# A routed mixture-of-experts kernel: expert 0's first places from four chunks instead of five, and one weight load issued earlier

## The chip, the cores and the metric

The kernel runs on one core of one Trainium2 chip. The time is the device time of one launch in microseconds (us); the kernel before has a median of 726.81 us over three runs (726.71 to 728.81). The engines are TensorE (PE, matrix products), VectorE (DVE), ScalarE (ACT), GpSimd (POOL) and SyncE (SP), which here only issues transfers. Each runs its own instructions in order and waits on semaphores for the others.

## The reference

An attention stage gives 2304 rows of 512 numbers. Two dense products, their elementwise product and a third and fourth product follow, and then a layer of eight experts, of which each row uses the one with the highest logit:

```python
x = attn_out.transpose(0, 2, 1, 3).reshape(2304, 512)
x = ((x @ w1) * (x @ w2)) @ w3 @ w_out            # "x2" in the kernel
logits = x @ w_gate                               # 8 experts
expert_idx = np.argmax(logits, axis=1)
gate_w = softmax(logits)[row, expert_idx]
for e in range(8):
    xe = x[expert_idx == e]
    out[expert_idx == e] = gate_w * (np.maximum(xe @ w1[e], 0) @ w2[e])
```

With the inputs that the reference draws, its own argmax sends 198 of the first 1536 rows to expert 0, 254 of the first 1920, and 296 of all 2304. All eight experts together get 296, 312, 212, 231, 358, 236, 341 and 318 rows.

## The kernel before

**Stages.** Attention runs over 16 pairs of heads and fills `x_t`. The dense layers then run over six chunks (`NC_` is 6) of 384 rows (`C`), three tiles of 128 rows each (`M3`). For a chunk, `products` makes the two products of eight column blocks `f` (PE, L818), ACT copies one of them (L1136), DVE multiplies (L1420), ACT and DVE split the product into a high and a low part (L1140, L1275), and `x2_tile` (L825) multiplies it with the folded third weight. Every matrix product of full precision is made of three products of parts (`PARTS`). ACT copies the finished tiles to `x2_sb` (L1145) and SP stores them to the DRAM table `x_rows` (L426).

**Routing.** While chunk c+1 is in `products`, DVE makes chunk c's logits (L1427), picks the expert (`choose_top`), the gate factor (`choose_gate`) and each row's place in its expert's list (`entries`); PE adds up how many earlier rows went to each expert (`ranks`). POOL writes row number and gate factor to those places of the DRAM table `expert_lists` by indirect transfers (`list_chunk`, L595). So the lists trail the products by one chunk.

**The last chunk.** There is no chunk behind the last one to hide its routing. The kernel therefore begins expert 0 before the lists are whole. Its first 256 places (`EARLY`, two tiles) come from the lists as they stand after five of the six chunks. As many places as are then still empty among these 256 are passed over: `seen_sum(32, ...)` on PE gives the number of rows so far (L875), DVE makes `bump` from it (L1544 to L1546) and adds it to the list position, so that the rows of the last chunk land behind place 256. SP reads the 256 entries (L443), POOL clears the two tiles `xg` and gathers the rows into them (L614, L617), PE transposes them (`to_columns`, L883), and ACT and DVE split them into `x_s` (L1196, L1275). Meanwhile PE makes the last chunk's three x2 tiles; the logits of its tiles 1 and 2 are made by PE (`x2_columns` L862, `x2_logits` L868), those of tile 0 by DVE.

**Expert 0.** `hidden_tile` (L891) makes the hidden layer of the 256 places in eight column blocks; ACT and DVE split each block (L1201, L1536) and also split expert 0's second weights (L1160, L1275), and between them DVE routes the last chunk. `result_part` (L899) makes the results of the two tiles. Before its last block PE transposes the third tile, which POOL gathers once all lists are written (L606); its 128 places go through `hidden_tile` and `result_part` by themselves. Then come experts 1 to 7, each with a width of 384, 320 or 256 places by its count (`by_count`); POOL scatters the results to `out` (L631). Places above 384 of an expert are done at the end in blocks of 128 (`overflow_loop`).

**Order.** All orders are written out by hand: each engine's block in the code is its queue. SP's queue around the last chunk is: expert 0's two weights (`load_e1(0)`, `load_e2(0)`, lines 432 and 435, 2 MB each), the 256 entries, the last chunk's x2 rows, the late entries, expert 1's entries, expert 1's two weights. `xg` of tiles 0 and 1 lies behind the weights' buffers in the memory of `x_t`, which is free once the last chunk is split (`s_x`).

Of the kernel before, what the change touches and what calls it, by code (L numbers as in the profile page):

```python
# [27 lines left out]
ALU = mybir.AluOpType  # L28
# [33 lines left out]
def attention_moe_kernel(nc, qk, v, vwin, w1, w2, w3t, wo, wg_rows, wgt, ew1, ew2, out):  # L62
# [7 lines left out]
    N, D = out.shape  # L70
# [3 lines left out]
    E_, _, FF = ew1.shape  # L74
    KD, KF, KFF = D // P, F // P, FF // P
# [12 lines left out]
    C = 384  # L88
    M3 = C // P
    NC_ = N // C  # L90
# [11 lines left out]
    EARLY_M = 2  # L102
    EARLY = EARLY_M * P
# [57 lines left out]
    xg = [at(f"xg{m}", [P, D], F32, (FO + 32768, FO + 34816, FIX + 4096)[m]) for m in range(M3)]  # L161
# [58 lines left out]
    with ExitStack() as ctx:  # L220
# [76 lines left out]
        s_oout, s_odone = sem("s_oout"), sem("s_odone")  # L297


        SEEN_AT = (NC_ - 1) * (M3 * E_ + 15)  # L300

        block = ctx.enter_context(nc.Block())

# [25 lines left out]
        def _(sp):  # L329
# [93 lines left out]
            def store_x2(c):  # L423
                for m in range(M3):
                    sp.wait_ge(s_x2free, c * M3 + m + M3 + 1)
                    sp.dma_start(x2_d[bass.ds(c * C + m * P, P), :], x2_sb[m][:]).then_inc(s_stored[m], 16)  # L426
# [4 lines left out]
            def load_e1(e):  # L431
                sp.dma_start(e1_raw[:], ew1[e].rearrange("(k p) f -> p k f", p=P)).then_inc(s_e1raw, 16)
# [8 lines left out]
            def load_first(m0, m1):  # L441
                for dst, done in ((entry_g, s_eg), (entry_y, s_ey)):
                    sp.dma_start(dst[:, m0:m1], lists[m0 * P:m1 * P, :].rearrange("(m p) c -> p m c", p=P)  # L443
                                 ).then_inc(done, 16)

            sp.wait_ge(s_x, NC_ * KD)
            load_e1(0)
            load_e2(0)
            sp.wait_ge(s_listed, 16 * (NC_ - 1) * M3)
            load_first(0, EARLY_M)  # L450
            store_x2(NC_ - 1)
            sp.wait_ge(s_listed, 16 * NC_ * M3)
            load_first(EARLY_M, M3)
            for m in range(M3):
                sp.wait_ge(s_xg[m], 16)
            load_entries(1, entry_g, s_eg)
            sp.wait_ge(s_e1, KD)
            load_e1(1)
            sp.wait_ge(s_e2, KFF)
            load_e2(1)  # L460
            with sp.Fori(1, E_ - 1) as e:
# [30 lines left out]
        def _(po):  # L492
# [98 lines left out]
            def list_chunk(c):  # L591
                po.wait_ge(s_entry, c + 1)
                settled(po)
                for m in range(M3):
                    nc.gpsimd.indirect_dma_start(  # L595
                        out=lists, out_offset=bass.IndirectOffsetOnAxis(ap=slot[:, m:m + 1], axis=0),
                        in_=entry[:, m, :], in_offset=None).then_inc(s_listed, 16)
                po.wait_ge(s_listed, c * 16 * M3 + 16 * M3)
                nc.gpsimd.sem_inc(s_entryfree, 1)

            nc.gpsimd.sem_inc(s_entryfree, 1)
            with po.Fori(0, NC_ - 1) as c:
                list_chunk(c)

            def gather(m):
# [3 lines left out]
                ).then_inc(s_xg[m], 16)  # L609

            for m in range(M3):
                po.wait_ge(s_stored[m], 16 * (NC_ - 1) + 16)
            for m in range(EARLY_M):
                chain.link(nc.gpsimd.memset(xg[m][:], 0.0))  # L614
            po.wait_ge(s_eg, 16)
            for m in range(EARLY_M):
                nc.gpsimd.indirect_dma_start(  # L617
                    out=xg[m][:], out_offset=None, in_=x2_d[0:N - C, :],
                    in_offset=bass.IndirectOffsetOnAxis(ap=entry_g[:, m, 0:1], axis=0),
                    bounds_check=N - C - 1, oob_is_err=False).then_inc(s_xg[m], 16)  # L620
            list_chunk(NC_ - 1)
            for m in range(M3):
                po.wait_ge(s_stored[m], 16 * NC_ + 16)
            po.wait_ge(s_eg, 32)
# [54 lines left out]
        def _(pe):  # L679
# [125 lines left out]
            pe.wait_ge(s_wlo, NP1)  # L805
            pe.wait_ge(s_w2lo, KD)

            def products(c):

                for f in range(KF):  # L810
                    pe.wait_ge(s_abfree, c * KF + f + 1)
                    for w in range(2):
                        for k in range(KD):
                            if f == 0 and w == 0:
                                pe.wait_ge(s_x, c * KD + k + 1)
                            for n, (s, r) in enumerate(PARTS):
                                col = (w * KD + k) * F + f * P
                                mm = nc.tensor.matmul(ps[:, 2 * (f % 2) + w, 0:C], w_s[:, s, col:col + P],  # L818
                                                      x_s[:, r, k, :], start=(k == 0 and n == 0),
                                                      stop=(k == KD - 1 and n == 2))  # L820
                    mm.then_inc(s_ab, 1)
# [50 lines left out]
            def seen_sum(col, done, chunks):  # L872
                for m in chunks:
                    nc.tensor.matmul(ps[:, 7, col:col + E_], ones[:], chosen[:, m, :], start=(m == 0), stop=False)
                nc.tensor.matmul(ps[:, 7, col:col + E_], ones[:], seen[:], start=not chunks, stop=True).then_inc(done, 1)  # L875
# [3 lines left out]
            def to_columns(e, tiles=range(M3)):  # L879
                for m in tiles:  # L880
                    pe.wait_ge(s_xg[m], e * 16 + 16)
                    for k in range(KD):
                        tr = nc.tensor.transpose(ps[:, T_BANK[m], P * k:P * (k + 1)], xg[m][:, P * k:P * (k + 1)],  # L883
                                                 ident[:])
                    tr.then_inc(s_t, 1)
# [17 lines left out]


            LAST = NC_ - 1
            products(LAST)
            for m in range(M3):
                pe.wait_ge(s_x2free, LAST * M3 + m + 1)
            ranks(LAST - 1)
            for f in range(KF):  # L910
                pe.wait_ge(s_p, LAST * KF + f + 3)
                x2_tile(f, 0)
            pe.wait_ge(s_entry, LAST)
            pe.wait_ge(s_route, SEEN_AT)
            seen_sum(32, s_sofar, ())
            for f in range(KF):
                x2_tile(f, 1)
            pe.wait_ge(s_abfree, NC_ * KF + 2)
            for f in range(KF):
                x2_tile(f, 2)  # L920
                if f == 3:
                    x2_columns(0, 1)
                if f == 5:
                    to_columns(0, range(EARLY_M))
            pe.wait_ge(s_wg, 32)
            x2_logits(0, 1)
            pe.wait_ge(s_e1, KD)
# [88 lines left out]
        def _(act):  # L1016
# [125 lines left out]
            def copy_x2(c, m):  # L1142
                act.wait_ge(s_x2, c * M3 + m + 1)
                act.wait_ge(s_stored[m], c * 16 + 16)
                copy(x2_sb[m][:], ps[:, 4 + m, :]).then_inc(s_x2free, 1)  # L1145
# [47 lines left out]
            def tokens_hi(e, tiles=range(M3)):  # L1193
                for m in tiles:
                    act.wait_ge(s_t, e * M3 + m + 1)
                    copy(x_s[:, HI, :, P * m:P * (m + 1)], ps[:, (2, 3, 7)[m], :].rearrange("p (k t) -> p k t", k=KD)  # L1196
                         ).then_inc(s_thi, 1)
# [19 lines left out]
            act.wait_ge(s_p, NC_ * KF + 2)  # L1217
            e1_hi(0)
            copy_x2(LAST, 0)
            copy_x2(LAST, 1)  # L1220
            x2_columns(0)
            tokens_hi(0, range(EARLY_M))
            copy_x2(LAST, 2)
            for f in range(KFF):
                hidden_hi(0, f, 0, EARLY)
# [44 lines left out]
        def _(dve):  # L1270
# [155 lines left out]
            def logit(m, e):  # L1426
                return nc.vector.tensor_tensor_reduce(  # L1427
                    out=junk[:], in0=x2_sb[m][:], in1=wg[:, e, :], scale=1.0, scalar=0.0,
                    op0=ALU.mult, op1=ALU.add, accum_out=logits[:, m, e:e + 1])
# [74 lines left out]
            with dve.Fori(1, NC_ - 1) as c:  # L1504
                chain.enter(c - 1, per)
                chunk(c)
                chain.leave(NC_ - 2)
            LAST = NC_ - 1
            PER_F = M3 * E_ // (KF - 2)
            turns = [(m, e) for e in range(E_) for m in range(M3)]  # L1510
            for m in range(M3):
                dve.wait_ge(s_x2free, LAST * M3 + m + 1)
            for f in range(KF):
                product(LAST, f)
                if f:
                    product_lo(LAST, f - 1)
                for m, e in turns[f * PER_F:(f + 1) * PER_F]:
                    chain.link(logit(m, e))
                if f == KF - 2:
                    choose_top(LAST - 1)  # L1520
            product_lo(LAST, KF - 1)
            choose_gate(LAST - 1)
            entries(LAST - 1)
            assert chain.turn * chain.per + chain.before + chain.steps == SEEN_AT
            e1_lo(0)

            def tokens_lo(e, tiles=range(M3)):
                for m in tiles:
                    dve.wait_ge(s_thi, e * M3 + m + 1)
                    cols = slice(P * m, P * (m + 1))  # L1530
                    lo(x_s[:, LO, :, cols], ps[:, (2, 3, 7)[m], :].rearrange("p (k t) -> p k t", k=KD),
                       x_s[:, HI, :, cols]).then_inc(s_tlo, 1)
# [4 lines left out]
                    h_s[:, HI, f, c0:c0 + width].bitcast(F32), ALU.max, ALU.subtract).then_inc(s_hfree, 1)  # L1537

            nc.vector.sem_inc(s_hfree, 2)
            dve.wait_ge(s_x2free, NC_ * M3 + 1)  # L1540
            for e in range(E_):
                chain.link(logit(0, e))
            dve.wait_ge(s_sofar, 1)
            chain.link(ts(bump[:], ps[:, 7, 32:33], -1.0, float(EARLY), ALU.mult, ALU.add))  # L1544
            chain.link(ts(bump[:], bump[:], 0.0, None, ALU.max))
            chain.link(tt(list_at[:, 0:1], list_at[:, 0:1], bump[:], ALU.add))  # L1546
            tokens_lo(0, range(EARLY_M))
            for n in range(2):
                dve.wait_ge(s_logit, n + 1)
                nc.vector.tensor_copy(logits[:, 1 + n, :], ps[:, 5 + n, 0:E_]).then_inc(s_lgfree, 1)  # L1550
# [98 lines left out]
```

## Time and profile before

| what | value |
|---|---|
| median of three runs | 726.81 us |
| the profiled execution | 728.08 us, span of the core 726.3 us |
| PE busy | 689.8 us (95% of the span) |
| DVE, ACT, POOL busy | 399.8, 271.3, 168.4 us |
| granted TensorE clock, mean | 0.976 of full |
| DMA | 84.00 MB, mean 116 GB/s |

PE is busy in all but a few slices of the page. Busy includes work at the half clock, so a full slice may still be a slow one: the row PEclk tells them apart. Rows of a timeline show the idle time before an instruction in brackets, with what ended it. The profiled execution is 1.27 us above the median of the runs, and its span is 1.78 us under its own time.

### The profile page before, as it was taken

Reading aid. Unit: us, or ns where it says so; the run is one execution under the profiler, and the core shown is the slowest. Engines: PE = TensorE matmul, PEld = TensorE weight load, DVE = VectorE, ACT = ScalarE, POOL = GpSimd, SP = SyncE. Lnnn points to the kernel's source line nnn. Section 1 sums busy time; section 2 is a strip of 40 time slices with the busy share of each in tenths; the row PEclk is TensorE's granted clock in tenths of the full one; section 3 lists DMA queues with packets and bytes.
Section 4 is the critical chain, followed back from the end, with each engine's and each line's share of the span. In section 5 each row is a group of like instructions: output and inputs, shape, how many; then the busy total and the mean of one; then the engine's idle time right before and its main releaser. Section 6 shows DMA issues by size and latency. Waiting matters only on the chain.

```text
span 726.3 us, 16237 instructions
## 1 busy us (share of the span) xinstructions
PE 689.8 (95%) x6093; PEld 618.6 (85%) x6094; DVE 399.8 (55%) x952; ACT 271.3 (37%) x600; POOL 168.4 (23%) x181
## 2 busy tenths in 40 slices
PE   5999999889999999999999999889999999999993
PEld 3777777689899899899998997779989999989882
DVE  6667776552237457377276487333647556356250
ACT  5455655621221213112112213324446555456220
POOL 3777776240000100100100103021321330321101
PEclk9999999979999999999999999799999999999997
DMA  9977876830010020300100800107466567365300
GB/s 269 230 212 231 226 193 178 223 126 1 1 45 1 10 34 0 40 4 0 44 0 0 259 18 29 45 15 276 132 224 233 164 228 241 116 240 187 115 16 23
DMA packets 44953, 84.00 MB, mean 116 GB/s; under 512 B 10830, under 2 KB 19024, under 8 KB 44784
## 3 DMA queue, kind: packets, MB, share of 16 engines
q1 hardware_dynamic: 40416, 72.26, 33.3%
q0 software_dynamic: 4496, 11.18, 4.8%
q8 instruction: 27, 0.44, 0.3%
q14 instruction: 14, 0.11, 0.0%
HBM read 73.83 MB, written 11.18 MB: 117 GB/s over the span
## 4 chain that ended last, share of the span: by engine, by line
PE 85%; DMA 5%; DVE 4%; issue 2%; POOL 1%; ACT 1%; SPq 0%; DVEq 0%; POOLq 0%
PE ps L818 28%; PE ps L891 14%; PE ps L899 14%; PE ps L825 12%; PE ps L686 6%; PE ps L749 3%; DMA xg<-x_rows,entry_g 2%; PE ps L711 2%; PE ps L728 2%; PE ps L701 1%; PE ps L732 1%; DVE w_s L1275 1%; PE ps L883 1%; PE ps L761 1%; DMA entry_g<-expert_lists 1%
## 5 line engine op out<-in xcount | busy, mean ns | idle before, releaser
L818 PE MATMUL ps<-x_s,w_s 128*128 128x384 f32 x1152 | 202.6, 336 | 2.2 <-DVE x_s L1275 2.2
L818 PEld LDWEIGHTS ps<-x_s,w_s 128*128 128x128 f32 x1152 | 201.6, 189 | 3.0 <-issue 2.6
L891 PE MATMUL ps<-x_s,w_s 128*128 128x256 f32 (+3 forms) x864 | 122.2, 302 | 1.9 <-DVE w_s L1275 1.0
L891 PEld LDWEIGHTS ps<-x_s,w_s 128*128 128x128 f32 x864 | 120.4, 192 | 3.4 <-issue 1.4
L899 PE MATMUL ps<-w_s,h_s 128*128 128x512 f32 x504 | 116.8, 391 | 0.0
L899 PEld LDWEIGHTS ps<-w_s,h_s 128*128 128x128 f32 x504 | 93.9, 188 | 19.1
L825 PE MATMUL ps<-w3o_s,h_s 128*128 128x512 f32 x432 | 102.1, 395 | 0.0
L825 PEld LDWEIGHTS ps<-w3o_s,h_s 128*128 128x128 f32 x432 | 81.2, 190 | 16.5
L1420 DVE TENSOR_TENSOR p_sb<-a_sb,ps 128x384 f32<-128x384 f32 x48 | 26.6, 554 | 117.7 <-ACT a_sb L1136 115.4
L1427 DVE CUSTOM_DVE_ANT_0 junk<-x_sb,wg 128x512 f32<-128x512 f32 x128 | 88.2, 689 | 4.1 <-DVE logits L1427 1.3
L595 POOL DMA_INDIRECT expert_lists<-entry,slot x18 | 20.6, 1145 | 294.3 <-DVE slot L1463 290.7
L1275 DVE TENSOR_TENSOR w_s<-e_raw,w_s 128x512 fp32r<-128x512 f32 (+1 forms) x96 | 81.3, 868 | 11.1 <-ACT w_s L1154 7.5
L1136 ACT COPY a_sb<-ps 128x384 f32<-128x384 f32 x48 | 23.1, 482 | 165.8 <-PE ps L818 165.8
L1536 DVE SCALAR_TENSOR_TENSOR h_s<-ps,h_s 128x256 fp32r<-128x256 f32 (+3 forms) x72 | 32.7, 454 | 88.2 <-ACT h_s L1201 88.1
L686 PE MATMUL ps<-w_s,w_s 128*128 128x512 f32 x192 | 50.7, 413 | 7.6 <-DVE w_s L1275 7.4
L1201 ACT ACTIVATE h_s<-ps 128x256 fp32r<-128x256 f32 (+3 forms) x72 | 29.4, 408 | 62.6 <-PE ps L891 62.6
L606 POOL DMA_INDIRECT xg<-x_rows,entry_g x22 | 22.6, 1026 | 122.9 <-DMA entry_g<-expert_lists 118.6
L686 PEld LDWEIGHTS ps<-w_s,w_s 128*128 128x128 f32 x192 | 35.5, 193 | 16.8 <-DVE w_s L1275 8.3
L631 POOL DMA_INDIRECT out<-y_sb,entry_y x24 | 25.7, 1069 | 64.6 <-ACT y_sb L1205 59.1
L1160 ACT CAST w_s<-e_raw 128x512 fp32r<-128x512 f32 x64 | 39.2, 612 | 0.0
L1205 ACT ACTIVATE y_sb<-ps,entry_y 128x512 f32<-128x512 f32 x24 | 16.1, 689 | 53.9 <-PE ps L899 53.9
L1154 ACT CAST w_s<-e_raw 128x1024 fp32r<-128x1024 f32 x32 | 31.2, 1052 | 7.9 <-DMA e_raw<-in_ew 7.1
(141 smaller groups left out, 661.4 us busy)
## 6 DMA issues: line engine op xcount, KB each, us to landing
e_raw<-in_ew SPq DMA_DIRECT2D x16, 2048.0 KB, 8.3
qk_b<-in_qk SPq DMA_DIRECT2D x16, 582.0 KB, 4.4
v_b<-in_v SPq DMA_DIRECT2D x16, 288.0 KB
x_rows<-x_sb SPq DMA_DIRECT2D x18, 256.0 KB, 4.5
w_r<-in_w3t SPq DMA_DIRECT2D x16, 256.0 KB, 3.0
vw_b<-in_vwin SPq DMA_DIRECT2D x16, 240.0 KB, 3.5
vw_b<-in_vwin SPq DMA_DIRECT2D x16, 192.0 KB, 4.0
w_r<-in_wo SPq DMA_DIRECT2D x8, 256.0 KB, 5.9
```

What stands on the lines that cost most here:

```text
L686: mm = nc.tensor.matmul(ps[:, bank, :], w3_s[q][:, s, k - HK * part, :], w_s[:, r, W2 + D * k:W2 + D * (k + 1)], start=(k == 0 and n == 0) ...
L818: mm = nc.tensor.matmul(ps[:, 2 * (f % 2) + w, 0:C], w_s[:, s, col:col + P], x_s[:, r, k, :], start=(k == 0 and n == 0), stop=(k == KD - 1 ...
L825: mm = nc.tensor.matmul(ps[:, 4 + m, :], h_s[:, s, f, P * m:P * (m + 1)], w3o_s[:, r, f, :], start=(f == 0 and n == 0), stop=(f == KF - 1 ...
L891: mm = nc.tensor.matmul(ps[:, f % 2, 0:width], w_s[:, s, k * FF + f * P:k * FF + (f + 1) * P], x_s[:, r, k, c0:c0 + width], start=(k == 0 ...
L899: mm = nc.tensor.matmul(ps[:, 4 + m, :], h_s[:, s, f, P * m:P * (m + 1)], w_s[:, r, col:col + D], start=(f == 0 and n == 0), stop=(f == KF ...
L1154: copy(w_s[:, HI, k * FF:(k + 1) * FF], e1_raw[:, k]).then_inc(s_e1hi, 1)
L1160: copy(w_s[:, HI, col:col + D], e2_raw[:, f]).then_inc(s_e2hi, 1)
L1201: scaled(h_s[:, HI, f, c0:c0 + width], ps[:, f % 2, 0:width], ACT.Relu).then_inc(s_hhi, 1)
L1275: return tt(o, whole, hi.bitcast(F32), ALU.subtract)
L1420: tt(p_sb[f % 2][:], a_sb[f % 2][:], ps[:, 2 * (f % 2) + 1, 0:C], ALU.mult).then_inc(s_abfree, 1)
L1427: return nc.vector.tensor_tensor_reduce(out=junk[:], in0=x2_sb[m][:], in1=wg[:, e, :], scale=1.0, scalar=0.0, op0=ALU.mult, op1=ALU.add, a ...
L1536: stt(h_s[:, LO, f, c0:c0 + width], ps[:, f % 2, 0:width], 0.0, h_s[:, HI, f, c0:c0 + width].bitcast(F32), ALU.max, ALU.subtract).then_inc ...
```

## The change

It has four parts.

1. The early lists: the 256 early places are read after four chunks are listed (`NC_ - 2` for `NC_ - 1` in SP's wait, POOL's waits, the bounds of the gather and `SEEN_AT`). POOL lists chunks 4 and 5 behind the two early gathers. `seen_sum(32, ...)` and the three `bump` steps move from behind the last products into them, so that chunk 4's entries of expert 0, too, land behind place 256.
2. SP reads the 256 entries ahead of expert 0's weights instead of behind them.
3. PE transposes the two early tiles after two blocks of x2 tile 1 (before: after six blocks of tile 2); ACT and DVE split them directly behind x2 tile 0's copy and expert 0's first weights.
4. SP issues expert 1's first weights (`load_e1(1)`) behind the last x2 rows, ahead of the late entries.

```diff
-        SEEN_AT = (NC_ - 1) * (M3 * E_ + 15)
+        SEEN_AT = (NC_ - 2) * (M3 * E_ + 15)
 # SP
             sp.wait_ge(s_x, NC_ * KD)
+            sp.wait_ge(s_listed, 16 * (NC_ - 2) * M3)
+            load_first(0, EARLY_M)
             load_e1(0)
             load_e2(0)
-            sp.wait_ge(s_listed, 16 * (NC_ - 1) * M3)
-            load_first(0, EARLY_M)
             store_x2(NC_ - 1)
+            sp.wait_ge(s_e1, KD)
+            load_e1(1)
             sp.wait_ge(s_listed, 16 * NC_ * M3)
             load_first(EARLY_M, M3)
             for m in range(M3):
                 sp.wait_ge(s_xg[m], 16)
             load_entries(1, entry_g, s_eg)
-            sp.wait_ge(s_e1, KD)
-            load_e1(1)
 # POOL
-            with po.Fori(0, NC_ - 1) as c:
+            with po.Fori(0, NC_ - 2) as c:
                 list_chunk(c)
             for m in range(M3):
-                po.wait_ge(s_stored[m], 16 * (NC_ - 1) + 16)
+                po.wait_ge(s_stored[m], 16 * (NC_ - 2) + 16)
+            po.wait_ge(s_x, NC_ * KD)
...
-                    out=xg[m][:], out_offset=None, in_=x2_d[0:N - C, :],
+                    out=xg[m][:], out_offset=None, in_=x2_d[0:N - 2 * C, :],
...
-            list_chunk(NC_ - 1)
+            for c in range(NC_ - 2, NC_):
+                list_chunk(c)
 # PE
+            def products(c, last=False):
                 for f in range(KF):
+                    if last and f == 2:
+                        pe.wait_ge(s_entry, c - 1)
+                        pe.wait_ge(s_route, SEEN_AT)
+                        seen_sum(32, s_sofar, ())
                     pe.wait_ge(s_abfree, c * KF + f + 1)
...
-            products(LAST)
+            products(LAST, last=True)
...
-            pe.wait_ge(s_entry, LAST)
-            pe.wait_ge(s_route, SEEN_AT)
-            seen_sum(32, s_sofar, ())
+            pe.wait_ge(s_abfree, NC_ * KF + 2)
             for f in range(KF):
                 x2_tile(f, 1)
-            pe.wait_ge(s_abfree, NC_ * KF + 2)
+                if f == 1:
+                    to_columns(0, range(EARLY_M))
             for f in range(KF):
                 x2_tile(f, 2)
                 if f == 3:
                     x2_columns(0, 1)
-                if f == 5:
-                    to_columns(0, range(EARLY_M))
 # ACT
             copy_x2(LAST, 0)
+            tokens_hi(0, range(EARLY_M))
             copy_x2(LAST, 1)
             x2_columns(0)
-            tokens_hi(0, range(EARLY_M))
             copy_x2(LAST, 2)
 # DVE
+                if f == 3:
+                    dve.wait_ge(s_sofar, 1)
+                    chain.link(ts(bump[:], ps[:, 7, 32:33], -1.0, float(EARLY), ALU.mult, ALU.add))
+                    chain.link(ts(bump[:], bump[:], 0.0, None, ALU.max))
+                    chain.link(tt(list_at[:, 0:1], list_at[:, 0:1], bump[:], ALU.add))
...
+            tokens_lo(0, range(EARLY_M))
             dve.wait_ge(s_x2free, NC_ * M3 + 1)
             for e in range(E_):
                 chain.link(logit(0, e))
-            (the wait for s_sofar and the same three steps on bump and list_at)
-            tokens_lo(0, range(EARLY_M))
```

What PE has in a row from the last chunk's products to expert 0's hidden layer; `seen` is the count of rows so far, `xg` the gathered early tiles, `x_sb` the x2 tiles. Before:

```order
L818 MATMUL ps<-x_s,w_s 128x384 x192
...
L825 MATMUL ps<-w3o_s,h_s 128x512 x24
L875 MATMUL ps<-seen,ones 128x8
L825 MATMUL ps<-w3o_s,h_s 128x512 x36
L862 MATMUL ps<-ident,x_sb_93 128x128 x4
L825 MATMUL ps<-w3o_s,h_s 128x512 x6
L883 MATMUL ps<-ident,xg_100 128x128 x4
L883 MATMUL ps<-ident,xg_101 128x128 x4
L825 MATMUL ps<-w3o_s,h_s 128x512 x6
L868 MATMUL ps<-wg_d,xo_t 128x8 x4
```

And now:

```order
L824 MATMUL ps<-x_s,w_s 128x384 x48
L881 MATMUL ps<-seen,ones 128x8
L824 MATMUL ps<-x_s,w_s 128x384 x144
...
L831 MATMUL ps<-w3o_s,h_s 128x512 x30
L889 MATMUL ps<-ident,xg_100 128x128 x4
L889 MATMUL ps<-ident,xg_101 128x128 x4
L831 MATMUL ps<-w3o_s,h_s 128x512 x30
L868 MATMUL ps<-ident,x_sb_93 128x128 x4
L831 MATMUL ps<-w3o_s,h_s 128x512 x12
L874 MATMUL ps<-wg_d,xo_t 128x8 x4
```

The eight transposes of `xg` stand 36 x2 products earlier in the queue and the one product with `seen` stands in the middle of the last products; nothing is added or dropped.

SP's queue from expert 0's weights to expert 1's (`entry_g` and `entry_y` are the entries for gather and scatter, `e_raw` the weights), before:

```order
L432 DMA e_raw<-in_ew 128x4x1024
L435 DMA e_raw<-in_ew 128x8x512
L443 DMA entry_g<-expert_lists 128x2x2
L443 DMA entry_y<-expert_lists 128x2x2
L426 DMA x_rows<-x_sb_92 128x512
...
L443 DMA entry_g<-expert_lists 128x2
L443 DMA entry_y<-expert_lists 128x2
L438 DMA entry_g<-expert_lists 128x3x2
L432 DMA e_raw<-in_ew 128x4x1024
L435 DMA e_raw<-in_ew 128x8x512
```

And now:

```order
L443 DMA entry_g<-expert_lists 128x2x2
L443 DMA entry_y<-expert_lists 128x2x2
L432 DMA e_raw<-in_ew 128x4x1024
L435 DMA e_raw<-in_ew 128x8x512
L426 DMA x_rows<-x_sb_92 128x512
...
L432 DMA e_raw<-in_ew 128x4x1024
L443 DMA entry_g<-expert_lists 128x2
L443 DMA entry_y<-expert_lists 128x2
L438 DMA entry_g<-expert_lists 128x3x2
L435 DMA e_raw<-in_ew 128x8x512
```

The early entries go ahead of 4 MB of weights, and one 2 MB load goes ahead of the late entries.

## Rows read from the trace of the kernel before

**Rows 1.** Waits of PE from 440 to 530: us in total, times, longest.

```profile
PE ps L883 <- DMA xg<-x_rows,entry_g: 6.7, 4, 4.2
PE ps L891 <- DVE w_s L1275: 1.0, 1, 1.0
PE ps L891 <- DVE h_s L1536: 0.9, 1, 0.9
```

**Rows 2.** Timeline of PE: start, us, instruction, idle before it.

```profile
436.37 5.70 PE L825 MATMUL ps<-w3o_s,h_s 128*128 128x512 f32 x24
...
456.40 1.12 PE L883 MATMUL ps<-ident,xg 128*128 128x128 f32 x4 [4.18 <-DMA xg<-x_rows,entry_g]
457.87 1.12 PE L883 MATMUL ps<-ident,xg 128*128 128x128 f32 x4 [0.35 <-DMA xg<-x_rows,entry_g]
...
477.23 1.70 PE L891 MATMUL ps<-x_s,w_s 128*128 128x256 f32 x12 [0.90 <-DVE h_s L1536]
478.77 9.71 PE L899 MATMUL ps<-w_s,h_s 128*128 128x512 f32 x42
490.43 0.63 PE L883 MATMUL ps<-ident,xg 128*128 128x128 f32 x4 [1.95 <-DMA xg<-x_rows,entry_g]
...
504.55 0.66 PE L883 MATMUL ps<-ident,xg 128*128 128x128 f32 x4 [0.25 <-DMA xg<-x_rows,entry_g]
```

**Rows 3.** Chain of waits by time: start, us, what; early lists to expert 1.

```profile
286.71 10.24 PE ps L825 x45
...
445.76 4.46 DMA expert_lists<-entry,slot
...
454.32 3.50 DMA xg<-x_rows,entry_g
...
465.81 0.71 PE ps L862 x4
...
467.95 0.79 PE ps L868 x8
...
475.49 0.18 DVE slot L1463
...
479.88 3.11 DMA expert_lists<-entry,slot
...
483.01 2.97 DMA entry_g<-expert_lists
...
497.59 6.91 DMA xg<-x_rows,entry_g
...
526.02 1.31 PE ps L883 x12
...
543.70 11.52 PE ps L891 x96
```

**Rows 4.** PE by stretch: us, busy (instructions), PEclk, DMA share, GB/s.

```profile
452.00:456.00 4.00, 0.22 (x1) 1.00 0.61 197
456.00:466.00 10.00, 9.25 (x36) 0.50 0.17 54
466.00:467.00 1.00, 1.00 (x10) 0.88 0.00 0
488.00:491.00 3.00, 1.05 (x8) 1.00 0.34 87
```

**Rows 5.** Timeline of POOL, SP and ACT (three answers), early side.

```profile
401.14 0.97 POOL L595 DMA_INDIRECT expert_lists<-entry,slot  x1 [0.30 <-issue]
404.44 0.40 SPq L432 DMA_DIRECT2D e_raw<-in_ew  x1
438.74 3.90 ACT L1154 CAST w_s<-e_raw 128x1024 fp32r<-128x1024 f32 x4 [0.67 <-DVE h_s L1275]
```

**Rows 6.** Timeline of DVE.

```profile
424.54 0.56 DVE L1420 TENSOR_TENSOR p_sb<-a_sb,ps 128x384 f32<-128x384 f32 x1 [0.33 <-DVE logits L1427]
...
441.11 4.63 DVE L1275 TENSOR_TENSOR w_s<-e_raw,w_s 128x1024 fp32r<-128x1024 f32 x4
...
451.53 0.16 DVE L1544 TENSOR_SCALAR bump<-ps 128x1 f32<-128x1 f32 x1
```

**Rows 7.** Transfers of `e_raw` to landing, 485 to 530.

```profile
DMA to landing us min/median/max: 8.0/8.6/15.6
```

More of the change, by code:

```diff
@@ L617, in _ @@
                 nc.gpsimd.indirect_dma_start(
-                    out=xg[m][:], out_offset=None, in_=x2_d[0:N - C, :],
+                    out=xg[m][:], out_offset=None, in_=x2_d[0:N - 2 * C, :],
                     in_offset=bass.IndirectOffsetOnAxis(ap=entry_g[:, m, 0:1], axis=0),
-                    bounds_check=N - C - 1, oob_is_err=False).then_inc(s_xg[m], 16)
-            list_chunk(NC_ - 1)
+                    bounds_check=N - 2 * C - 1, oob_is_err=False).then_inc(s_xg[m], 16)
+            for c in range(NC_ - 2, NC_):
+                list_chunk(c)
             for m in range(M3):
@@ L806, in _ @@
             pe.wait_ge(s_w2lo, KD)
-            def products(c):
+            def products(c, last=False):
                 for f in range(KF):
+                    if last and f == 2:
+                        pe.wait_ge(s_entry, c - 1)
+                        pe.wait_ge(s_route, SEEN_AT)
+                        seen_sum(32, s_sofar, ())
                     pe.wait_ge(s_abfree, c * KF + f + 1)
@@ L1508, in _ @@
             LAST = NC_ - 1
+            assert chain.turn * chain.per + chain.before + chain.steps == SEEN_AT
             PER_F = M3 * E_ // (KF - 2)
@@ L1523, in _ @@
             entries(LAST - 1)
-            assert chain.turn * chain.per + chain.before + chain.steps == SEEN_AT
             e1_lo(0)
@@ L1542, in _ @@
                 chain.link(logit(0, e))
[L1543 to L1546, printed above, removed]
-            tokens_lo(0, range(EARLY_M))
             for n in range(2):
```

## Prediction

> **What bounds the kernel now.** I read the page first. PE is busy for 95% of the span, so only three things can shorten this kernel: PE's idle stretches, PE at the half clock, and fewer products. The change drops no product. I therefore asked next for PE's waits around the last chunk. From 440 to 530 there are six of any size [rows 1]: 4.18 and 0.35 us for expert 0's two early tiles, 0.90 for DVE's split in the last hidden block, 1.95 for the late third tile, 0.25 for expert 1's third tile [rows 2], and 1.0 for expert 1's split weights [rows 1]. The reader is to see that the transposes of the early tiles (L883) hold up everything behind them, although none of the next products needs them at once: PE takes its queue in order.
>
> Third, the clock by stretch [rows 4]. PE is almost idle from 452 to 456. From 456 to 466 it is busy for 9.25 of 10 us but at a granted clock of 0.50, that is 1.2 GHz, and in the slice after that 2.4 GHz is back. So the wait costs twice: once as a wait, once as work at half speed behind it. The wait of 1.95 at 488 to 490 left the clock at 1.00 [rows 4].
>
> Fourth, the chain of waits by time [rows 3] tells why the early tiles are late: chunk 4's list transfers land at 450.22 (445.76 + 4.46), then the entries are read, then the gather takes 3.50. All of this starts only when DVE has routed chunk 4, behind the last products.
>
> **The change, part 1 and 3: early tiles.** Chunk 3's last list transfer is issued at 401.14 [rows 5], 35 us ahead of the end of the last products at 436.37 [rows 2]. Landing 3 to 4.5 us later, entries some 3, two gathers: by the durations of rows 3 the tiles are there at 401.1 + 1.0 + 4.5 + 3.0 + 3 (clearing and two issues) + 6.9, that is about 420 with the slowest rows. PE now wants them after 24 + 6 x2 products, at 436.37 + 30 x 0.228 = 443.2 (10.24 / 45 is 0.228, [rows 3]). Some 23 us are to spare, so both waits (4.53 us) go. Nothing is late in their place: the logits of tile 1 need ACT's copies, which now lie 12 x2 products behind x2 tile 1's end as before.
>
> What the same work costs without wait and at the full clock: 8 transposes at 1.31 / 12 = 0.109 are 0.87, six x2 products are 1.37, the eight passes of logits 0.79, the first hidden block 12 x 11.52 / 96 = 1.44 [rows 3]. These 4.47 us stood, before, between PE's running dry at 452.22 (456.40 less 4.18, [rows 2]) and 465.81, where the transposes behind the first hidden block start [rows 3]. Now the first hidden block ends at 452.22 + 4.47 = 456.69, since only the place of the transposes changed. The gain is 465.81 - 456.69 = 9.12 us: 4.53 of waits and 4.59 of half clock. The check: from 456.40 to 465.81 less 0.35 are 9.06 us of work, twice 4.53.
>
> **From there to the end of the hidden layer** DVE sets the pace. PE's last hidden block starts at 477.23, 11.42 behind 465.81, after a wait for DVE of 0.90 [rows 2]. In that stretch only the four transposes at 465.81 ran slow (0.71 for 0.44), so I take 11.42 - 0.27 = 11.15. PE alone would want 0.44 + 6 x 1.44 + 0.79 + 0.2 = 10.1, so its wait is about 1.1 now, and the hidden layer ends 9.4 earlier.
>
> **The late tile.** DVE's last slots (475.49 + 0.18) come 9.4 earlier too, and the chain from there, three list transfers, entries and gather, takes until 490.43: 14.8 us [rows 2, 3]. PE's 42 result products (9.71) keep their length, so PE waits about 1.95 again, and the clock holds as in rows 4. Sum so far 9.4. Bounds on this chain from the rows: the entries landed in 2.97 and the lists in 3.11 here, in 4.46 for the lists of chunk 4, and a gather took 3.50 or 6.91 [rows 3]. So it can be 1.4 + 3.4 longer, and it can be shorter by at most the wait, 1.95.
>
> **Part 2, SP's order.** The weights were issued at 404.44 and first read by ACT at 438.74 [rows 5]. Two 2 MB loads together took 15.6 to land [rows 7]. They now wait for chunk 3's lists and go out some 2 us later, and land by about 422 beside the gathers. 17 us are to spare: cost nothing. If that cover were gone, each us of delay would be one of ACT's and PE's.
>
> **The bump on DVE.** Three steps from 451.53 move into the last products, about 0.6 us with their waits. DVE has 0.33 idle ahead of each product there [rows 6], and PE runs two blocks ahead of what it needs from DVE, so two blocks swallow it. Without cover it would cost 0.6. Behind the new wait for `seen_sum` on DVE are four products' blocks, but that sum is made by PE two blocks earlier and it waits for DVE's own slots of chunk 3, which POOL had taken by 401.14 [rows 5]: nothing. The one small product costs PE under 0.1 in its new place as in the old. Moving the split of the early tiles ahead of tile 0's logits on DVE also costs nothing: `e1_lo` ends at 445.74 [rows 6], two splits of 0.7 and eight logits of 0.73 end at 453, before the first hidden block does.
>
> **Part 4, expert 1's weights.** `load_e1(1)` goes out behind the last x2 rows at about 456 and lands 8.0 to 8.6 later [rows 7], at 465. DVE's last slots come at 466.3, so the list transfers just miss it. It gives something back: the gather of expert 1's tiles took 6.91 beside 4 MB of weights against 3.50 without [rows 3], and PE waited 0.25 for it. With 2 MB in its way the wait goes, 0.25 us. PE's wait of 1.0 for expert 1's split weights stays: ACT can only start on them when PE has read the old ones. The bounds are 0 and 0.25 plus 1.0; I take 0.25.
> The Trainium skill, "DMA: Bandwidth & Descriptors", section "SWDGE vs HWDGE vs iDMA", says that transfers of GpSimd and of the other engines sit in different queues inside each DMA engine, which serves them in turn. The pair 3.50 and 6.91 of rows 3 agrees. By that rule a load that still runs at 467 would stretch the late chain; rival C below has it, worked out from rows.
>
> **Sum.** 9.12 + 0.27 + 0.25 = 9.6 us. The profiled execution took 728.08, so it would be 718.5. It lay 1.27 above the median of the runs, 726.81. I forecast the median: 717.2 us, or 0.987 of before.
>
> **Rivals.**
> A, the clock halves again, later. The new schedule leaves PE waits of about 1.1 and 1.95. If the late wait grows to the 4.2 us that let the clock fall before, the work behind it runs at 1.2 GHz for about as long as in rows 4, 9.25 us busy, which costs 4.6, plus some 2 of wait. Gain 3.0: 723.8. For it: the late chain is all transfers, with bounds of +4.8. Against it: 1.95 left the clock alone. A milder form, clock lost behind a wait of 2, gives 721.8.
> The Trainium skill, "TensorE: Matmul & The Clock Gate", section "Loop structure matters more than you think", says that a long wait for a transfer between products drops the clock, so that the products behind it run slow. The trace agrees for the wait of 4.18 and not for that of 1.95 (rows 2 and 4), and by the rule this rival is the one to fear: a late chain that is a few us longer than here is charged twice.
>
> B, the half clock stays although the wait goes, as its fall might hang on more than that idle stretch, or its length in the timed runs might be shorter than in the profiled one, which was 1.27 slower than the median. Gain 9.6 less up to 4.6: down to 5.0, 721.8. Against: the clock was still 1.00 while PE ran dry from 452 to 456 [rows 4], and fell behind that.
>
> C, the load of expert 1 collides with the last lists: they land in 4.46 instead of 3.11, or the gather in 6.91. Gain 9.6 - 1.4 to 9.6 - 3.4: 718.6 to 720.6. For it: the two are only about 1 us apart.
>
> D, slower than before: expert 0 overflows its 384 places. With more empty places passed over, its list ends later. The places passed over are 256 - 198 = 58 now, 2 before, and 296 + 58 = 354. From 385 on, that is with more than 128 rows of expert 0 in chunks 4 and 5, one block runs in `overflow_loop` behind the last scatter: two loads (15.6, rows 7), 32 products of 128 and 8 of 512 in plain float32 (64 times 0.109, some 7), and gather-sized transfers of 3.5 to 7. About 29 less 9.6: 746. Against: the drawn inputs have 98 there.
>
> E, the gain is given back: the late chain does not move because something in it hangs on what was not moved. Then PE waits 11 us at the late tile: 726.8, no change. Against: each link from the hidden layer on starts from PE's first hidden block.
>
> **Chances.** The forecast 0.70, A 0.08, B 0.06, C 0.10, D 0.02, E 0.04. Faster by over 0.3% (2.2 us, about what a measurement of this kernel tells from no change): 0.94; within 0.3%: 0.04; slower: 0.02. The low end of the range is the forecast with the late wait gone, 717.2 - 1.95 = 715.2, rounded to 715.0. The high end takes in C and the milder A and B, 721.8.
>
> **What would show it.** Right: no wait at the early transposes, PEclk 1.00 throughout 450 to 480, the first hidden block's end near 457 and the wait at the last hidden block near 1.1, the wait for the late tile near 2, no wait for expert 1's tiles, and everything from expert 1 on about 9.6 earlier with its lengths unchanged. Wrong: a slice of PEclk at 0.50 after 440, a late wait above 3, expert 0's second weights or early entries showing up as releasers, or a load of `e_raw` behind the last scatter.

## The result and the profile after

The changed kernel takes 719.52 us (median of four runs, 717.63 to 720.4), against 727.28 us for the kernel before in the same comparison: ratio 0.9896, 95% interval 0.9871 to 0.992. A second comparison of the same code, of five rounds, gave 0.9858 (0.9829 to 0.9886). So it is faster by 7.6 to 10.3 us; forecast were 9.6 us, a ratio of 0.987 and a median of 717.2, 2.3 below the one measured here. The profiled execution has a span of 717.8 us, 8.5 less than before. Disturbed executions (some 10 us longer, of either kernel) are left out of the ratios, and the one profiled for the first run with added products below, 741.86 us, is such an execution.

PE's waits from 435 to 530 (us in total, times, longest), which answer to [rows 1]:

```profile
PE ps L889 <- DMA xg<-x_rows,entry_g: 4.0, 1, 4.0
PE ps L897 <- DVE w_s L1278: 1.1, 1, 1.1
PE ps L897 <- DVE h_s L1544: 0.9, 1, 0.9
```

Of the four waits for gathered tiles one is left. The timeline of PE (start, us, instruction, idle before it) shows which, beside [rows 2]:

```profile
434.03 7.07 PE L831 MATMUL ps<-w3o_s,h_s 128*128 128x512 f32 x30
...
440.93 1.03 PE L889 MATMUL ps<-ident,xg 128*128 128x128 f32 x8
...
452.63 1.69 PE L897 MATMUL ps<-x_s,w_s 128*128 128x256 f32 x12
...
465.47 1.70 PE L897 MATMUL ps<-x_s,w_s 128*128 128x256 f32 x12 [0.91 <-DVE h_s L1544]
467.01 9.71 PE L905 MATMUL ps<-w_s,h_s 128*128 128x512 f32 x42
480.70 1.08 PE L889 MATMUL ps<-ident,xg 128*128 128x128 f32 x4 [3.98 <-DMA xg<-x_rows,entry_g]
...
494.81 1.50 PE L889 MATMUL ps<-ident,xg 128*128 128x128 f32 x12
...
502.90 14.34 PE L897 MATMUL ps<-x_s,w_s 128*128 128x320 f32 x96 [1.11 <-DVE w_s L1278]
```

The eight transposes of the early tiles follow the x2 products without idle time, and the result products start at 467.01 instead of 478.77. The late tile now costs 3.98 where it cost 1.95. The clock by stretch (us, busy with instructions, PEclk, DMA share, GB/s), beside [rows 4]:

```profile
440.00:452.00 12.00, 12.00 (x62) 1.00 0.12 44
452.00:466.00 14.00, 13.09 (x115) 1.00 0.48 171
477.00:480.00 3.00, 0.00 (x0) 1.00 0.31 82
481.00:484.00 3.00, 3.00 (x10) 0.50 0.64 136
484.00:500.00 16.00, 16.00 (x126) 1.00 0.54 181
```

The half clock of 456 to 466 is gone, and a shorter one, some 3.4 us with the parts of a slice at its two ends, stands behind the longer late wait. Two of the things that the prediction had named as signs of being wrong are thus there: a late wait above 3, and a slice at 0.50 after 440. The chain of waits (start, us, what) tells why that wait grew, beside [rows 3]:

```profile
463.73 0.18 DVE slot L1466
...
468.11 4.14 DMA expert_lists<-entry,slot
...
472.26 4.18 DMA entry_g<-expert_lists
...
477.28 3.29 DMA xg<-x_rows,entry_g
```

The lists landed in 4.14 instead of 3.11 and the entries in 4.18 instead of 2.97, with the DMA engines nearly idle around them (a share of 0.06 or less from 466 to 476). From DVE's last slots to the late transposes are 16.8 us (463.91 to 480.70) instead of 14.8.

One part of the 8.5 us of span is no work of the change: the last chunk's x2 products began at 434.03 here and at 436.37 before, 2.3 earlier, in code that is the same but for the one product with `seen` and the bump steps. Over all traces below that start scatters from 434.0 to 437.1 in the kernel before and its variants, and from 434.0 to 437.6 in the changed kernel and its own. So I compare one stretch from here on: from the start of the last chunk's first x2 product (L825, now L831) to expert 1's first hidden product. Before it is 511.68 - 436.37 = 75.31 us, after 502.90 - 434.03 = 68.87. Behind the stretch both take the same: 214.6 and 214.9 to the end of the span. The row of before at its end:

```profile
511.68 14.34 PE L891 MATMUL ps<-x_s,w_s 128*128 128x320 f32 x96 [1.00 <-DVE w_s L1275]
```

### The profile page after: what moved, and what is told of

The parts are those of the page before. It is cut to its first block, busy times and chain, and to the rows that moved or that the text cites. A ratio compares the mean times of both kernels' runs of the same rounds, so it can differ in the third digit from the quotient of the medians.

```text
span 717.8 us, 16235 instructions
## 1 busy us (share of the span) xinstructions
PE 687.7 (96%) x6093; PEld 617.9 (86%) x6094; DVE 398.7 (56%) x952; ACT 271.0 (38%) x600; POOL 166.6 (23%) x181
## 3 DMA queue, kind: packets, MB, share of 16 engines
q1 hardware_dynamic: 40416, 72.26, 33.9%
## 4 chain that ended last, share of the span: by engine, by line
PE 90%; DVE 3%; DMA 2%; issue 1%; ACT 1%; POOL 1%; SPq 0%; DVEq 0%; POOLq 0%
PE ps L824 28%; PE ps L897 16%; PE ps L905 14%; PE ps L831 14%; PE ps L688 6%; PE ps L751 3%; PE ps L713 2%; PE ps L730 2%; PE ps L734 2%; PE ps L763 1%; DVE w_s L1278 1%; PE ps L889 1%; PE ps L703 1%; DMA w_r<-in_w3t 1%; DMA entry_g<-expert_lists 1%
## 5 line engine op out<-in xcount | busy, mean ns | idle before, releaser
L831 PE MATMUL ps<-w3o_s,h_s 128*128 128x512 f32 x432 | 100.7, 391 | 0.0
L831 PEld LDWEIGHTS ps<-w3o_s,h_s 128*128 128x128 f32 x432 | 80.5, 188 | 16.3
```

The source lines that it names most:

```text
L831: mm = nc.tensor.matmul(ps[:, 4 + m, :], h_s[:, s, f, P * m:P * (m + 1)], w3o_s[:, r, f, :], start=(f == 0 and n == 0), stop=(f == KF - 1 ...
```

## The experiments

All were timed in rounds against the kernel before. What stayed open after the first traces: is the longer late chain a price of the change or chance, and how much of the gain is clock?

**The changed kernel once more.** No edit.

> The changed kernel once more, to see what of its trace repeats. In the first trace its late chain (last slots written by DVE to the late tile's transposes) took 16.8 us against 14.8 of the kernel before, PE waited 3.98 for it and the clock fell to half for about 3.5 us. Theory T1 (chance: these landing times scatter from execution to execution by 1 to 2 us): the chain comes out anywhere between 14 and 17, and the clock falls only when the wait is near 4. Theory T2 (the early load of expert 1's weights, or something else in the change, lengthens it): it is again 16.5 or more. Time 717.2 to 720, ratio 0.987 to 0.991.

Ratio 0.9858 (0.9829 to 0.9886). The late tile in PE's timeline:

```profile
480.17 0.63 PE L889 MATMUL ps<-ident,xg 128*128 128x128 f32 x4 [2.77 <-DMA xg<-x_rows,entry_g]
```

The late chain took 15.6 us, PE waited 2.77 and the clock stayed at 1.00. The stretch is 66.33 us, 2.5 less than in the first trace of the same code: 1.2 of the wait, and 1.3 of the half clock (from the late tile's transposes to expert 1's are 12.81 us here and 14.11 there). T1 is what this speaks for: these landing times scatter, and the half clock at 481 stood behind a long draw.

**Part 4 undone.**

```diff
             store_x2(NC_ - 1)
-            sp.wait_ge(s_e1, KD)
-            load_e1(1)
             sp.wait_ge(s_listed, 16 * NC_ * M3)
...
             load_entries(1, entry_g, s_eg)
+            sp.wait_ge(s_e1, KD)
+            load_e1(1)
```

> The changed kernel with part 4 undone: expert 1's first weights are issued behind expert 1's entries, as before. T2: the late chain goes back to 14.8, PE waits 2 there, the clock holds, and the kernel gets 2 to 3.5 us faster than the changed one. T1: the load landed at about 460, 4 us ahead of the last lists, so the chain does not care; the only effect is on the gather of expert 1's tiles, which again runs beside 4 MB: 7 us instead of 4 to 5, and 0 to 0.3 us slower than the changed kernel.

Ratio 0.9863 (0.9827 to 0.99). PE's timeline at the late tile and at expert 1's third tile:

```profile
481.36 0.63 PE L889 MATMUL ps<-ident,xg 128*128 128x128 f32 x4 [2.77 <-DMA xg<-x_rows,entry_g]
...
495.41 0.66 PE L889 MATMUL ps<-ident,xg 128*128 128x128 f32 x4 [0.19 <-DMA xg<-x_rows,entry_g]
```

The late chain is 15.6 us with the early load (the trace above) and without it, so T2 falls. The small wait of 0.25 that part 4 was to remove is back as 0.19, with a gather that landed 6.8 us after its issue. The stretch is 66.64, 0.3 longer. That is all of part 4, and far too small for the timed runs.

**Products added in the idle stretch before.**

```diff
+            def fill(n):
+                for i in range(n):
+                    nc.tensor.matmul(ps[:, 0, :], w_s[:, HI, 0:P], w_s[:, HI, 0:D],
+                                     start=(i == 0), stop=(i == n - 1))
                 if f == 5:
+                    fill(16)
                     to_columns(0, range(EARLY_M))
```

> The kernel before, with 16 added products of 128x512 (results unused) on PE ahead of the transposes of the early tiles, where PE sat idle for 4.18 us. They take 16 x 0.228 = 3.65 us. Nothing else changes. Theory K1 of the prediction (the half clock behind that wait hangs on the idle stretch alone, and half of the 9.1 us gain is clock): the clock stays at 1.00 from 440 to 480, the work behind the wait runs 4.6 us faster, and the kernel is 4 to 4.6 us faster than before, 0.994. Rival K2 (the fall has another cause, such as the transposes or logits): PEclk is again 0.50 behind 456, and the time is that of before.

Ratio 0.9998 (0.9975 to 1.0022): no gain. Of its profile, with a span of 740.0 us, I read only this stretch. PE's timeline and its clock:

```profile
452.79 3.81 PE L907 MATMUL ps<-w_s 128*128 128x512 f32 x16
457.58 0.66 PE L883 MATMUL ps<-ident,xg 128*128 128x128 f32 x4 [0.98 <-DMA xg<-x_rows,entry_g]
459.03 0.66 PE L883 MATMUL ps<-ident,xg 128*128 128x128 f32 x4 [0.78 <-DMA xg<-x_rows,entry_g]
```

```profile
453.00:457.00 4.00, 3.60 (x16) 1.00 0.59 196
457.00:460.00 3.00, 1.63 (x10) 0.98 0.34 87
460.00:466.00 6.00, 6.00 (x25) 0.50 0.13 48
```

The waits shrank to 0.98 and 0.78, and still the clock fell behind the second group of transposes. K1 in its plain form, one long idle stretch, does not explain this fall. Four transposes stand between the two waits and four behind the second. The Trainium skill, "TensorE: Matmul & The Clock Gate", section "Part 4: PE-mode transpose", says that a transpose does not count as busy for the clock in the way that other products do; this trace agrees with it, one fall behind waits of 0.98 and 0.78 with transposes between and behind. But it is one case, and it is not shown that an execution of the usual length would do the same.

**More products, none of the stretch idle.** As before, but `fill(22)` ahead of the first tile's transposes and `fill(4)` ahead of the second's.

> The kernel before with 22 added products of 128x512 (results unused) ahead of the first early tile's transposes and 4 ahead of the second's, 5.9 us of PE work, enough to leave no idle there. With 16 the clock still fell, behind waits of 0.98 and 0.78 and two groups of transposes. K1 (the fall hangs on PE standing nearly still from its last product before the early tiles to its first one behind them, transposes in between included): the clock stays at 1.00 from 440 to 480, the work behind runs 4.6 us faster less up to 1 us by which the added products overrun the transfers; 3.5 to 4.6 us faster than before, ratio 0.994 to 0.995. K2 (the transposes or logits bring the clock down whatever stands before them): half clock again, and 0.5 to 1 us slower than before.

Ratio 1.0011 (0.9982 to 1.004). In the trace the clock did stay up (1.00 from 440 to 480), and the stretch is 72.97 us for 75.31 of the first trace of before. The timed runs show none of it. So the trace of before had to be doubted.

**The kernel before once more, and the last experiment again.**

> The kernel before, unchanged, against itself: a second trace of it, and what the comparison gives for no change. What is open: the added products kept the clock up (PEclk 1.00 from 430 to 520, 2.3 us less in the trace between the last products and expert 1), yet the timed runs showed no gain (0.998 to 1.004). S1: the half clock is part of every execution of the kernel before; then this trace again shows some 9 to 10 us at 0.50 behind the early tiles' wait, and the first comparison with added products was unlucky. S2: the length of the slow stretch varies from execution to execution; then it may be 4 to 10 us here. The late chain took 14.8 us in the first trace and 15.6 to 16.8 in all later ones, of whichever kernel: if that first value was a low draw, it is above 15.3 here. Ratio 0.997 to 1.003.

> The kernel before with the 22 and 4 added products, once more. S1: 2 to 3 us faster than before (4.6 of clock, less 0.8 of overrun and up to 1 by which the late chain does not follow), ratio 0.996 to 0.997. S2 or a clock that costs less in the timed runs than in the profiled one: 0.998 to 1.002.

The kernel before against itself gave 1.0012 (0.9987 to 1.0038), the added products 0.9997 (0.9971 to 1.0023). The second trace of the kernel before, clock by stretch and then PE's timeline:

```profile
452.00:455.00 3.00, 0.00 (x0) 1.00 0.54 170
456.00:459.00 3.00, 2.71 (x11) 0.50 0.12 48
459.00:480.00 21.00, 20.09 (x151) 1.00 0.05 15
```

```profile
455.71 1.11 PE L883 MATMUL ps<-ident,xg 128*128 128x128 f32 x4 [3.72 <-DMA xg<-x_rows,entry_g]
...
487.51 0.63 PE L883 MATMUL ps<-ident,xg 128*128 128x128 f32 x4 [2.68 <-DMA xg<-x_rows,entry_g]
```

The same code waits 3.72 instead of 4.18 and then runs at half clock for some 3.4 us instead of 10.2. Its stretch is 508.39 - 436.13 = 72.26 us, 3 less than in the first trace. S2 holds. Its late chain took 15.5 us: the 14.8 of the first trace was a short draw of the kernel before itself. With 26 added products the stretch was 72.97 and 71.14: against 75.31 and 72.26 that is 1.7 less on average, at the edge of what those comparisons could tell (the interval reaches 0.9971, 2.1 us). The clock in the second trace with them:

```profile
453.00:480.00 27.00, 26.09 (x182) 1.00 0.08 21
```

**Products added before the late tile.**

```diff
                 if f == KFF - 2:
                     pe.wait_ge(s_count, 2)
+                    pe.wait_ge(s_hfree, KFF + 2)
+                    fill(8)
                     to_columns(0, range(EARLY_M, M3))
```

> The changed kernel with 8 added products of 128x512 (results unused) ahead of the late tile's transposes, 1.8 us of the time in which PE waits for it. By K1 the wait shrinks from about 4 to about 2, the clock stays at 1.00, and where the plain changed kernel loses 1.6 us to the clock this one does not: 0 to 1.8 us faster than the changed kernel, 716 to 719. If the late chain is short in these executions (wait of 2 anyway), no difference. K2: half clock behind the wait as before.

Ratio 0.9868 (0.9837 to 0.9899). PE waited 0.95 behind the added products, the stretch is 66.35 us, as in the second trace of the changed kernel (66.33), where the clock had held by itself. No difference, as expected for that case. Whether it would save the 1.3 us that the half clock cost in the first trace was not seen.

**Part 3 undone.** The transposes go back behind six blocks of x2 tile 2, the splits on ACT and DVE to their old places.

```diff
                 x2_tile(f, 1)
-                if f == 1:
-                    to_columns(0, range(EARLY_M))
...
                     x2_columns(0, 1)
+                if f == 5:
+                    to_columns(0, range(EARLY_M))
...
             copy_x2(LAST, 0)
-            tokens_hi(0, range(EARLY_M))
             copy_x2(LAST, 1)
             x2_columns(0)
+            tokens_hi(0, range(EARLY_M))
...
-            tokens_lo(0, range(EARLY_M))
             dve.wait_ge(s_x2free, NC_ * M3 + 1)
             for e in range(E_):
                 chain.link(logit(0, e))
+            tokens_lo(0, range(EARLY_M))
```

> The changed kernel with part 3 undone: the early tiles are transposed after six blocks of x2 tile 2, and ACT and DVE split them behind tile 1's copies and tile 0's logits, as before. Theory G1 (the gain is all in the tiles being there; where PE takes them does not matter): no wait at the transposes, clock 1.00, first hidden block at the same place, the time of the changed kernel within 0.3 us. Rival G2 (the splits so late in the queue delay the first hidden block): PE waits 0.3 to 1 us for DVE's split before it.

Ratio 0.9891 (0.986 to 0.9921). PE's timeline:

```profile
450.41 1.04 PE L889 MATMUL ps<-ident,xg 128*128 128x128 f32 x8
451.20 1.63 PE L831 MATMUL ps<-w3o_s,h_s 128*128 128x512 f32 x6
452.66 0.95 PE L874 MATMUL ps<-wg_d,xo_t 128*128 128x8 f32 x8
453.47 1.68 PE L897 MATMUL ps<-x_s,w_s 128*128 128x256 f32 x12
```

No wait anywhere up to the hidden layer. From the first x2 product to the first hidden product are 18.60 us, the same as in the changed kernel. G1 holds: the new place of the transposes gives nothing by itself. With parts 2 and 4, each also undone alone, this leaves the earlier lists as what removed the waits; the lists with none of the other parts were not run.

**Part 2 undone.** `load_e1(0)` and `load_e2(0)` again ahead of the wait for the lists and `load_first`.

> The changed kernel with part 2 undone: SP issues expert 0's 4 MB of weights ahead of the early entries. The entries' transfers and the gathers queue behind or beside 4 MB and land up to 15 us later, at about 420, which is 20 us before PE wants them: the time of the changed kernel within 0.3 us. If the order mattered, a wait at the early transposes (442) would show.

Ratio 0.9885 (0.9848 to 0.9921); the early transposes have no wait, 18.63 us to the first hidden product. The gathers are issued at 421.4 and 423.0 instead of 407.7 and 409.4 and land within 3.8 us, with the transposes at 442.31: the cover is ample either way.

**The last chunk's routing first.** If DVE's last slots start the late chain, they should be made as early as they can.

```diff
 # PE
-                if f == 3:
+                if f == 2:
                     ranks(LAST)
 # ACT: gate_exp(LAST) ahead of e2_hi(0, 2) instead of behind it
 # DVE
                         hidden_lo(0, f, 0, EARLY)
-                        e2_lo(0, f)
...
-                if f == 3:
+                if f == 2:
                     choose_gate(LAST)
-                if f == 4:
+                    dve.wait_ge(s_total, 1)
                     entries(LAST, last=True)
+                if f == 7:
                     (the counts)
-                e2_lo(0, f)
+                if f >= 4:
+                    e2_lo(0, f - 4)
+            for f in range(4, KFF):
+                e2_lo(0, f)
```

> The changed kernel with the last chunk's routing taken first on DVE: the gate and the places come behind hidden block 2 instead of 3 and 4, the splits of expert 0's second weights move behind the hidden blocks' splits (from block 4 on), PE makes the ranks behind block 2. DVE's last slots should come at about 461.2 for 463.9 (on the changed kernel's scale), so the late chain starts 2.7 us earlier, and PE's wait of 0.9 for DVE in the last hidden block goes. The late tile then lands 2.7 us earlier: PE waits 1 to 2 instead of 2.8 to 4. Theory L1 (the late chain bounds this stretch): 2.7 us faster than the changed kernel, some 4 where the clock fell; 714 to 716. Rival L2 (the deferred splits of the second weights make PE wait in the results): 0.5 to 1.5 us of new waits at the result products, and a gain of 1 to 2.

714.91 us, ratio 0.9823 (0.979 to 0.9855). PE's timeline:

```profile
463.29 4.57 PE L897 MATMUL ps<-x_s,w_s 128*128 128x256 f32 x36 [0.17 <-DVE h_s L1544]
467.69 9.71 PE L905 MATMUL ps<-w_s,h_s 128*128 128x512 f32 x42
478.30 0.63 PE L889 MATMUL ps<-ident,xg 128*128 128x128 f32 x4 [0.89 <-DMA xg<-x_rows,entry_g]
```

The wait of 0.90 in the hidden blocks is down to 0.17, that for the late tile from 2.77 to 0.89. DVE's last slots end 27.3 us behind the first x2 product instead of 29.9, and the stretch is 63.73 us, 2.6 less than 66.33. L1 holds, and no result product waits for the deferred splits. Parts 2 and 3 undone, timed in the same comparison, had 0.9885 and 0.9891.

**And expert 1's weights by quarters.**

```diff
             def hidden_tile(turn, f, c0, width, e=None):
                 pe.wait_ge(s_hfree, turn * KFF + f + 1)
                 for k in range(KD):
+                    if e is not None and f == 0:
+                        pe.wait_ge(s_e1, e * KD + k + 1)
...
             def expert(e, width, last):
-                pe.wait_ge(s_e1, e * KD + KD)
```

> The changed kernel with the last chunk's routing first on DVE (714.9 us, ratio 0.982 in the last comparison) and one thing more: PE's first hidden block of experts 1 to 7 waits for the split weights one quarter at a time instead of for all four. For expert 1 PE waited 1.1 us for the last quarter; three quarters of the first block are 9 products of 0.149, 1.3 us, which can go ahead. Expected: that wait falls from 1.1 to under 0.2, the other experts had no wait there, 1 us faster, ratio 0.981. Rival: the three added waits in each of the seven experts cost PE's queue as much as they give, and nothing changes.

712.65 us where the kernel before had 724.19 in that comparison: ratio 0.9826 (0.9795 to 0.9858). In the trace the wait of 1.1 is gone and the stretch is 61.41 us, 2.3 less again; 0.9 of these is the late wait, gone with a late chain of 14.5 us at most, a lucky draw. The timed ratio is that of the kernel without this edit, so its 1 us is seen in the trace only. Both ratios are below those of the changed kernel, 0.9896 and 0.9858, though the intervals touch that of the second.

## Why the prediction was right in the sum, and where it was not

**Early tiles, right.** Both waits are gone and nothing is late in their place. From the first x2 product to the end of the hidden layer are now 467.01 - 434.03 = 32.98 us, in the first trace of before 478.77 - 436.37 = 42.40: 9.42 less, for the 9.4 forecast from that same trace. But against the second trace of before (475.12 - 436.13 = 38.99) it is 6.0: 4.0 of waits and 2.0 of half clock. The term of 4.59 us for the half clock was read from one execution with a slow stretch of 10.2 us; another one has 3.4 and a term of 2.0. The mechanism was right, and what that term is worth in a typical execution is not settled. The sum of terms from one execution inherits what that execution drew. The prediction had put this under rival B and its 1.27 us above the median was a hint of it.

**The late chain, mis-sized.** The step "the chain from there keeps its 14.8 us" failed. In the twelve other traces of all these kernels it took 14.2 to 16.8 us, eight of them 15.3 to 15.9; only two were shorter than 14.8. So the late tile comes 0.8 to 2 us later than forecast in the two traces of the changed kernel. In the first the clock fell there too: rival A, with the wait of about 4 that it had named (3.98), but 3.4 us at half clock and a cost of 1.3 instead of 4.6. Rival C (the load of expert 1 collides with the lists) did not happen. The load landed 8.7 us after its issue at 453.01, ahead of the slots at 463.73, and undoing it left the chain at 15.6.

**Parts 2 and 4, the bump, the order: right, and small.** The weights had cover. The moved bump steps took what idle time DVE had and no product of PE waited. Part 4 gave about 0.2 us, as forecast. The wait of 1.0 for expert 1's split weights stayed, as forecast, at 1.1.

**Rivals D and E.** No block ran behind the last scatter, and the late chain moved with the hidden layer.

**The sum.** The stretch fell from 75.31 and 72.26 to 68.87 and 66.33 in two traces each, 6.2 us on average and 3.4 to 9.0 by pairs. The timed runs say 7.6 and 10.3, and the forecast of 9.6 lies between. Part of the gap is the first trace of the changed kernel: with part 2, 3 or 4 undone, or products added before the late tile, the stretch took 66.16, 66.00, 66.64 and 66.35. The average of all six is 66.7, which is 7.1 less than before.

The rest may be clock. Each timed execution has a mean granted clock over its whole length. Over the executions in the comparison that gave 0.9858 it averages 0.9812 for the changed kernel and 0.9749 for the kernel before. That is an estimated 9 us less at 1.2 GHz (0.0063 x 2 x 720), nearer to the 10.2 us of the first trace than to the 3.4 of the second. But added products raised this mean too, from 0.975 to 0.978, 0.976 to 0.977 and 0.977 to 0.982 in their three comparisons, and no time was gained. It also takes in code that the change does not touch: between 132 and 155 the two traces of before have 13.7 and 20.5 us at half clock, both of the changed kernel 20.5. So the share of the clock in the gain stays open, between the 2.0 and 4.6 us of the two traces. With that term open and the late chain too short in the prediction, the good agreement of the sum is in part luck.

## What to carry to other kernels

When a stage waits for a chain of small transfers, ask first whether the chain can start from older data with room left for the rest: here four chunks of six were enough, and the other parts of the change gave 0.3 us or nothing. Then start the next such chain as early as its producer can, ahead of any work that has slack behind it: that gave another 2.6 us in the trace. A term that comes from one draw of a clock or of a landing time needs a second profile before it is used as a size.

## What the hardware showed that I had not expected

Waits of PE for these tiles in all the traces and the granted clock behind them; the lengths at half clock are read from slices of 1 us:

| wait, us | behind it |
|---|---|
| 4.18 | half clock for 10.2 us |
| 3.98 | half clock for 3.4 us |
| 3.72 | half clock for 3.4 us |
| 0.98 and 0.78, transposes between and behind | half clock for 6.8 us (the profile of 740 us) |
| 3.78 | half clock for 23.9 us (the same profile) |
| 3.06, 2.77, 2.77, 2.68, 2.57, 2.45, 1.95 and shorter | 2.4 GHz throughout |

The way back to 2.4 GHz takes very different times, with PE busy but for one short wait (0.29 and 0.35): after 3.72 and 4.18 us of waiting the same code needed 3.4 and 10.2 us. Two small reads of the entries by SP, both with nearly idle DMA engines, differ by their place: the 2 KB of the early tiles, at about 450 in the kernel before and its variants, took 1.8 to 2.4 us in five traces, the 1 KB of the late tile 2.9 to 4.2 in thirteen. Why the smaller one takes longer is not shown.
